# Feature 128 of the first up-projection: a fourth TensorE product replaced by a ScalarE start of the sum

## The edit

ScalarE now writes the term of feature 128 of slice s into PSUM (`extra`): each partition of `eb` holds the row of data, and the scale of the activation is that partition's weight `we`. TensorE adds its three products to it, without start=True, and the fourth product is gone. The row of data is broadcast to 128 partitions by a DMA from a scratch tensor; the weights are stored to a scratch tensor and loaded with four bytes a piece, high and low parts added on GpSimd. In flip1 and flip2 start=True is given once per bank instead of once per 128 columns.

```diff
-EOW = 5 * TW
+EOW = 4 * TW
...
-    e_dram = nc.dram_tensor("e_scratch", [2, B * K2, N1], fp32).ap()
+    e_dram = nc.dram_tensor("e_scratch", [B * K2, N1], fp32).ap()
+    we_dram = nc.dram_tensor("we_scratch", [NF, 2, PT], fp32).ap()
...
-    W1e = at("W1e", o1 + 32 * KB, [PT, F], f32r)
+
+    we_parts = at("we_parts", o1 + 32 * KB, [PT, NF, 2], fp32)
+    we = at("we", o1 + 32 * KB + 256, [PT, NF], fp32)
...
+    eb = at("eb", o3 + 16 * KB, [PT, 2, TW], fp32)
...
-            sp.wait_ge(ul_ready, 2)
-            for part in range(2):
-                sp.dma_start(e_dram[part, 0:two, :], f32(e_hl[0:two, part, 0, :])).then_inc(e_stored, 16)
-                sp.dma_start(e_dram[part, two:two + B, :], f32(e_hl[0:B, part, 1, :])).then_inc(e_stored, 16)
-            sp.wait_ge(e_stored, 64)
-            sp.wait_ge(e_zero, 1)
+            sp.wait_ge(u_ready, 2)
+            sp.dma_start(e_dram[0:two, :], e_row[0:two, 0, :]).then_inc(e_stored, 16)
+            sp.dma_start(e_dram[two:two + B, :], e_row[0:B, 1, :]).then_inc(e_stored, 16)
+            sp.wait_ge(e_stored, 32)
 
             def load_e(t):
-                for p, part in ((0, 0), (PT // 4, 0), (PT // 2, 1)):
-                    src = e_dram[part:part + 1, NQ * t:NQ * (t + 1), :].rearrange("o q k -> o (q k)")
-                    sp.dma_start(f32(eo(t, 4)[p:p + 1, :]), src).then_inc(e_in[t % 2], 16)
-
+                src = e_dram[NQ * t:NQ * (t + 1), :].rearrange("q k -> (q k)").partition_broadcast(PT)
+                sp.dma_start(eb[:, t % 2, :], src).then_inc(e_in[t % 2], 16)
+
+
+            def load_we(n, a, b):
+                sp.wait_ge(w1l_ready, b // 2)
+                sp.dma_start(we_dram[a:b, :, :], f32(W1[0:1, a:b, 2:4, :])).then_inc(we_stored[n], 16)
+                sp.wait_ge(we_stored[n], 16)
+                sp.dma_start(we_parts[:, a:b, :], we_dram[a:b, :, :].rearrange("f k p -> p f k"),
+                             allow_slow_non_contiguous=True).then_inc(we_in[n], 16)
+
+            load_we(0, 0, LATE_F)
             load_e(0)
             load_e(1)
+            load_we(1, LATE_F, NF)
             for t in range(NT - 1):
                 if t + 2 < NT:
-                    sp.wait_ge(up_done, NF * (t + 1))
+                    sp.wait_ge(extra_ready, NF * (t + 1))
                     load_e(t + 2)
                 store(y_dram, t, t + 1, TW)
...
-                for p, part in ((0, 2), (32, 3), (64, 2)):
-                    row = f32(W1e[p:p + 1, :]).rearrange("p (f c) -> p f c", f=NF)[:, a:b, :]
-                    gp.dma_start(row, f32(W1[0:1, a:b, part, :])).then_inc(w1e_in, 16)
-                gp.wait_ge(w1e_in, 48 * (n + 1))
+                gp.wait_ge(we_stored[n], 16)
                 gp.memset(f32(W1[0:1, a:b, 2:4, :]), 0.0).then_inc(w1_ready, 1)
+                gp.wait_ge(we_in[n], 16)
+                gp.tensor_tensor(we[:, a:b], we_parts[:, a:b, 0], we_parts[:, a:b, 1], ALU.add).then_inc(we_ready, 1)
...
-                mm(o, W1[:, f, 0, :], eo(t, 0), start=True, stop=False)
-                mm(o, W1[:, f, 0, :], eo(t, 2), start=False, stop=False)
-                mm(o, W1[:, f, 1, :], eo(t, 0), start=False, stop=False)
-                mm(o, W1e[:, f * PT:(f + 1) * PT], eo(t, 4), start=False, stop=True).then_inc(up_done, 1)
+                pe.wait_ge(extra_ready, s + 1)
+                mm(o, W1[:, f, 0, :], eo(t, 0), start=False, stop=False, skip_group_check=True)
+                mm(o, W1[:, f, 0, :], eo(t, 2), start=False, stop=False, skip_group_check=True)
+                mm(o, W1[:, f, 1, :], eo(t, 0), start=False, stop=True, skip_group_check=True).then_inc(up_done, 1)
...
+            def extra(s):
+                t, f = s // NF, s % NF
+                if f == 0:
+                    act.wait_ge(e_in[t % 2], 16 * (t // 2 + 1))
+                if s == 0:
+                    act.wait_ge(we_ready, 1)
+                if s == LATE_F:
+                    act.wait_ge(we_ready, 2)
+                if s < 2 or (t < LAST and f == FLIP_AT[t]):
+                    act.wait_ge(eol_ready, t + 1 if s < 2 else t + 2)
+                if s >= 2:
+                    act.wait_ge(comb_ready, s - 1)
+                fn(PQ[:, s % 2, 0:TW], eb[:, t % 2, :], ACT.Copy, scale=we[:, f:f + 1]).then_inc(extra_ready, 1)
...
+            extra(0)
+            extra(1)
             copy_q(0)
             for s in range(S1):
                 t, f = s // NF, s % NF
                 flip_next = t < LAST and f == FLIP_AT[t] - 1
+                flip_after = t < LAST and f == FLIP_AT[t] - 2
                 if f == 2 and t:
                     y_plus(t - 1)
                 if not flip_next and s + 1 < S1:
                     copy_q(s + 1)
                 neg(s)
+                if s + 2 < S1 and not flip_after and not flip_next:
+                    extra(s + 2)
...
                 if flip_next and t:
                     eo_hi(t + 1)
                 if flip_next:
+                    extra(s + 1)
                     copy_q(s + 1)
+                    extra(s + 2)
```

More of the change, by code:

```diff
@@ L117, in program @@
     mcf = at("mcf", o6, [PT, 2 * PT], fp32)
-    e_hl = at("e_hl", o6 + 1024, [C47 // 2, 2, 2, N1], f32r)
+    e_row = at("e_row", o6 + 1024, [C47 // 2, 2, N1], fp32)
     warm = at("warm", o6 + 2048, [PT, 1], fp32)
@@ L138, in program @@
         w1_done, w1h_ready, w1l_ready = sem("w1_done"), sem("w1h_ready"), sem("w1l_ready")
-        w1e_in, w1_ready, w2_ready = sem("w1e_in"), sem("w1_ready"), sem("w2_ready")
+        we_stored, we_in = [[sem(f"{name}{n}") for n in range(2)] for name in ("we_stored", "we_in")]
+        we_ready = sem("we_ready")
+        w1_ready, w2_ready = sem("w1_ready"), sem("w2_ready")
         raw_free, w3_stored, w4_stored, stage_ready = sem("raw_free"), sem("w3_stored"), sem("w4_stored"), sem("stage_ready")
@@ L144, in program @@
         f1_done, t1a_ready, t1b_ready = sem("f1_done"), sem("t1a_ready"), sem("t1b_ready")
-        u_done, uh_ready, ul_ready = sem("u_done"), sem("uh_ready"), sem("ul_ready")
-        e_zero, e_stored, e_in = sem("e_zero"), sem("e_stored"), [sem("e_in0"), sem("e_in1")]
+        u_done, u_ready = sem("u_done"), sem("u_ready")
+        e_stored, e_in = sem("e_stored"), [sem("e_in0"), sem("e_in1")]
+        extra_ready = sem("extra_ready")
         f2_done, eoh_ready, eol_ready = sem("f2_done"), sem("eoh_ready"), sem("eol_ready")
@@ L300, in _ @@
             gp.dma_start(alpha_sb[:, :], alpha).then_inc(alpha_in, 16)
[L301 to L304, removed]
             W2_LOADS = NF * D // 512
@@ L443, in flip1 @@
                         o = PQ[:, c % 2, k * PT:(k + 1) * PT]
-                        ins = mm(o, xr[:, c % XS, k * PT:(k + 1) * PT], m47[:, :], start=True, stop=True)
+                        ins = mm(o, xr[:, c % XS, k * PT:(k + 1) * PT], m47[:, :], start=k % XH == 0, stop=True,
+                                 skip_group_check=True)
                     ins.then_inc(f1_done, 1)
@@ L493, in flip2 @@
                     for n, (c, cs) in enumerate(parts):
-                        ins = mm(o, T1[:, c, :], m64[cs], start=n == 0, stop=n == len(parts) - 1)
+                        ins = mm(o, T1[:, c, :], m64[cs], start=q % (NQ // 2) == 0 and n == 0, stop=n == len(parts) - 1,
+                                 skip_group_check=True)
                 ins.then_inc(f2_done, 1)
@@ L505, in up1 @@
                     pe.wait_ge(eol_ready, t + 1)
-                    pe.wait_ge(e_in[t % 2], 48 * (t // 2 + 1))
                 if s >= 2:
@@ L666, in _ @@
                     for n, (r, o) in enumerate(U_PARTS):
-                        fn(e_hl[0:r, 0, n, :], ACC[0:r, 0, o:o + N1], ACT.Copy).then_inc(uh_ready, 1)
+                        fn(e_row[0:r, n, :], ACC[0:r, 0, o:o + N1], ACT.Copy).then_inc(u_ready, 1)
                 t1_copy(c)
@@ L813, in _ @@
                     w1_lo(c - 2)
[L814 to L817, removed]
                 t1_copy(c)
```

## What the kernel has to compute

```python
X = np.fft.fft(np.fft.fft(x, axis=1), axis=2).real      # (2, 3008, 256)
h = X @ w_in                                            # first block, (6016, 2048)
g = np.where(h > 0, h, np.exp(np.minimum(h, 0)) - 1)
y = g @ w_out                                           # (6016, 256)
h = y @ w_in2                                           # second block
out = (np.maximum(h, 0) + alpha * np.minimum(h, 0)) @ w_out2
```

## Where the time went without the edit

| | before |
|---|---|
| time, median of 3 runs (range) | 984.11 us (982.59 to 984.53) |
| the profiled execution: its time, its span | 983.52 us, 981.7 us |
| TensorE matmul busy in the span | 964.7 us (98%), 4,466 instructions |
| VectorE, ScalarE, GpSimd busy | 784.3, 621.1, 165.3 us |
| from 200 to 280 us: TensorE, VectorE, ScalarE busy | 80.00, 67.59, 63.01 of 80 us |
| from 500 to 980 us: the same | 475.17, 385.04, 258.82 of 480 us |
| TensorE granted clock, 200 to 280 us | 1.00 (2.4 GHz) |

### One profiled run, no edit

The page is one execution under the profiler, slowest core; times in us unless marked ns, Lnnn a source line. Parts: engine busy times, 40 slices in busy tenths (PEclk is TensorE's granted clock), DMA queues, the critical chain, the costliest instruction groups (busy, mean ns, idle before and its releaser), DMA issues.

```text
span 981.7 us, 12208 instructions
## 1 busy us (share of the span) xinstructions
PE 964.7 (98%) x4466; PEld 800.9 (82%) x4466; DVE 784.3 (80%) x879; ACT 621.1 (63%) x808; POOL 165.3 (17%) x186
## 2 busy tenths in 40 slices
PE   7999999999999999999999999999999999999997
PEld 5877888888888888888888888888888888888886
DVE  3369997897887998889788788788878878877765
ACT  2358887887887787777755556555555555655453
POOL 3357431231321651017100000000000000000000
PEclk9999999999999999999999999999999999999999
DMA  8501030210211345321310110011011011000101
GB/s 235 161 22 55 1 140 1 97 43 1 97 44 75 108 165 208 153 90 72 108 38 1 44 44 0 1 44 43 1 44 43 0 38 44 1 1 1 43 1 43
DMA packets 11031, 57.69 MB, mean 59 GB/s; under 512 B 1706, under 2 KB 2410, under 8 KB 7388
## 3 DMA queue, kind: packets, MB, share of 16 engines
q1 hardware_dynamic: 6188, 28.44, 8.3%
q0 software_dynamic: 4784, 28.48, 8.1%
HBM read 32.88 MB, written 24.01 MB: 58 GB/s over the span
## 4 chain that ended last, share of the span: by engine, by line
PE 58%; DVE 2%; issue 0%; ACT 0%; DVEq 0%; ACTq 0%
PE ACC L581 9%; PE ACC L583 9%; PE ACC L582 9%; PE PQ L533 8%; PE PQ L535 8%; PE PQ L534 8%; PE ACC L551 2%; PE ACC L556 2%; PE ACC L552 2%; DVE Gl L865 1%; PE PQ L514 0%; PE PQ L515 0%; PE PQ L516 0%; PE PQ L520 0%; PE PQ L519 0%
## 5 line engine op out<-in xcount | busy, mean ns | idle before, releaser
L551 PE MATMUL ACC<-Gh,W 128*128 128x512 f32 x372 | 144.9, 389 | 2.5 <-DVE Gl L865 2.4
L552 PE MATMUL ACC<-Gl,W 128*128 128x512 f32 x372 | 143.7, 386 | 0.0
L865 DVE SCALAR_TENSOR_TENSOR Gl<-G,Gh 128x1024 fp32r<-128x1024 f32 (+1 forms) x96 | 121.9, 1270 | 26.9 <-ACT Gh L687 26.2
L867 DVE TENSOR_TENSOR Gl<-G,Gh 128x1024 fp32r<-128x1024 f32 (+1 forms) x96 | 115.2, 1200 | 17.4 <-ACT Gh L689 17.0
L842 DVE SCALAR_TENSOR_TENSOR G<-H,G 128x1024 f32<-128x1024 f32 (+1 forms) x96 | 126.8, 1321 | 0.6 <-ACT G L708 0.6
L581 PE MATMUL ACC<-Gh,W 128*128 128x512 f32 x324 | 124.8, 385 | 2.1 <-DVE Gl L867 2.1
L689 ACT ACTIVATE Gh<-G 128x1024 fp32r<-128x1024 f32 (+1 forms) x96 | 100.3, 1045 | 39.6 <-DVE G L857 34.7
L583 PE MATMUL ACC<-Gh,W 128*128 128x512 f32 x324 | 124.5, 384 | 0.0
L582 PE MATMUL ACC<-Gl,W 128*128 128x512 f32 x324 | 124.5, 384 | 0.0
L857 DVE SCALAR_TENSOR_TENSOR G<-H,G 128x1024 f32<-128x1024 f32 (+1 forms) x96 | 115.5, 1203 | 3.3
L556 PE MATMUL ACC<-Gh,W 128*128 128x512 f32 x372 | 113.4, 386 | 0.0
(11 more groups left out here) (116 smaller groups left out, 1795.9 us busy)
## 6 DMA issues: line engine op xcount, KB each, us to landing
w_scratch<-stage POOLq DMA_DIRECT2D x4, 1792.0 KB, 7.2
xr<-in_x SPq DMA_DIRECT2D x16, 384.0 KB, 4.0
raw<-in_w POOLq DMA_DIRECT2D x24, 256.0 KB, 4.5
W3a<-w_scratch POOLq DMA_DIRECT2D x3, 1792.0 KB, 12.0
y_scratch<-y_st SPq DMA_DIRECT2D x5, 1024.0 KB, 3.9
y_in<-y_scratch SPq DMA_DIRECT2D x5, 1024.0 KB, 4.8
out_y<-y_st SPq DMA_DIRECT2D x5, 1024.0 KB, 3.9
w_scratch<-stage POOLq DMA_DIRECT2D x4, 1024.0 KB, 4.9
```

The source lines that it names most:

```text
L551: mm(o, W2[:, f, 0, sl], Gh[:, j, c:c + w], start=f == 0, stop=False)
L552: mm(o, W2[:, f, 0, sl], Gl[:, j, c:c + w], start=False, stop=False)
L865: stt(Gl[:, j, 0:n], G[:, j, 0:n], bias, f32(Gh[:, j, 0:n]), ALU.add, ALU.subtract).then_inc(lo_ready, 1)
```

## Measured

New time over old: 0.9964, so close to no change.

| | before | after |
|---|---|---|
| time, median (range, runs) | 983.67 us (982.27 to 984.84, 11) | 979.50 us (978.11 to 982.47, 11) |
| ratio | | 0.9964 (0.9951 to 0.9976) |
| profiled execution: time, span | 983.52, 981.7 us | 978.80, 976.7 us |
| TensorE matmul instructions | 4,466 | 4,370 |
| 200 to 280 us: TensorE, VectorE, ScalarE busy | 80.00, 67.59, 63.01 us | 78.76, 69.49, 75.92 us |

A forecast was written before the change was run, and what follows sets the result against it. The prediction took TensorE to set the pace in the first block: 984.1 - 21.8 (removed products) + 1 (slices delayed) + 1 (start) + 0.5 (load) = about 965 us, 8 times in 10 between 960 and 977 us.

The forecast's parts named there:

- 96 x 0.227 = 21.8 us of TensorE time, all on the path: First block: one matrix product of 19 removed in each of 96 slices, 0.227 us each, saves 21.8 us.
- Its delay of the hi part by 0.5 us uses up most of the slack: First-block slices: ScalarE's new operation delays the hi part 0.5 us, using most of the Gl part's slack; 1 us lost.
- It still fits, with only 0.14 us to spare: First block: ScalarE's slice becomes about 3.94 us with the new operation, against the new 4.08 us slice.
- About 1 us lost at the start: Block start: the two first ScalarE operations stand behind the late folds, ahead of products beginning at 57.48; about 1 us lost.
- half a microsecond for the load of small pieces: Start: transposing load of 3,072 four-byte pieces begins near 43 us at the earliest, landing by 57 uncertain; 0.5 us on average.
- TensorE should not wait for: First block: the new operation of slice s+2 stands about two microseconds ahead of the products adding to it, so no wait.
- The strongest way to the other side: First block: ScalarE's extra 0.6 us not overlapped, 4.4 us a slice, load 5 us late: about 997 us; chance of slower 0.09.

## Afterwards

### Why the forecast of 965 us was wrong

The direction was right and the size was not: 4.2 us gained where 19 were forecast. Two terms of the sum failed. The main cause, 7.9 of the 15.1 us that are missing (19.3 less 4.2), is that TensorE was not the limit everywhere: one product less in each of 96 slices, counted as 21.8 us, gave 13.9 when ScalarE's new operation was left out too and nothing was paid for it (970.9 us). The second cause, 7.2 us, is the new operation, which costs 9.7 us where 2.5 were taken off for it, its start and its loads. With the same work but the operation moved one place, behind the one that makes Gh, 5.6 of the 9.7 us came back (975.0 us). So a large part of its price, more than half by the medians, is the place that delays Gh and Gl, for which TensorE waits in the end.

- "96 x 0.227 = 21.8 us of TensorE time, all on the path." This step failed, by 7.9 us. One product less, with nothing paid for it, gave 13.9 us; one product more than before cost 16.4. An ordinary slice did follow TensorE (4.31 us with 19 products, 4.08 with 18), but three kinds of slice did not. The slice in which y is copied out of PSUM rose from 4.44 to 4.67 to 5.15 us without the new operation. The slice of the next tile's transform and the one behind it gave 0.23 us for two products, because the first waits for EO, which ScalarE and VectorE make from the result of the transform. And in tiles 1 and 6, where GpSimd splits weights and y, single slices of 4.4 to 5.5 us remained, so that these tiles gave 1.1 and 0.8 us instead of 3.6 and 3.4. There VectorE's operations on two tiles in SBUF took 1.5 to 2.2 us beside GpSimd's instead of 1.1 to 1.2. In tile 1 this is seen to cost: in two profiled executions whose code is the same up to there, one slice takes 9.88 and 11.21 us, with an operation of VectorE's at 1.23 us in the one and 2.19 beside GpSimd's in the other. In tile 6 it is not shown: with GpSimd's splits doubled that tile was no longer, and the 2.3 us came behind it.
- "Its delay of the hi part by 0.5 us uses up most of the slack, so some slices will lose a tenth or two: 1 us." This step failed too; the mechanism was right and the term several times too small. The operation costs 9.7 us at the median, or 8.4 between executions in which TensorE's clock was the same. In the profiled executions 3.1 us of this stand in the ordinary slices of tiles 2 to 5, mostly as tenths, 1.8 in their slices with the copies of y, where ScalarE and VectorE each have 1.0 and 1.2 us more to do, 0.7 at their transforms and 1.5 in tile 1. With the copies cut to 32 columns after four tiles the changed kernel gained 4.0 us, and with the operation over half of the columns 5.6 us (974.9 us).
- "It still fits, with only 0.14 us to spare." This held for the ordinary slice: with the operation moved one place these slices take 4.08 us, TensorE's own time. It held because two errors cancel. The new operation was put at 0.5 us from start to start, after a copy without a scale held in memory, and took 0.61. On the other side the step from the exponential to the copy of Q went into the sum at 1.04 us, as it stood ahead of a wait in the kernel before (248.07 less 247.03), and is 0.95 where nothing is waited for. So ScalarE needs about 3.95 us of 4.08, as forecast; the 4.09 from one copy of Q to the next contain a short wait for TensorE. What failed is to have stopped there, at the ordinary slice. The Trainium skill, ScalarE: Activation LUTs, section "What ACT_TABLE_LOAD costs", states 186 ns and 0.833 ns a column for the operation with immediates, about 93 ns more for each operand of one value a partition, and an overlap of about 93 ns. By it the new operation, an estimate, has 705 ns and 612 from start to start. The trace agrees, with 683 and 610.
- "About 1 us lost at the start", and half a microsecond for the load of small pieces. The load was in time: it was issued at 46.83 us, and GpSimd added its parts at 50.63 us, while the first new operation ran at 56.32. The first product of P waited 0.57 us and the second slice began 0.6 us later after the first than before. Here the forecast was near enough.
- "TensorE should not wait for" the new operation. After tile 1 that held: its matmuls waited for it three times, all before 71 us, 1.5 us together.
- The strongest way to the other side, 4.4 us a slice, did not come in this order; with the operation behind the exponential slices of 4.4 us alternated with 4.1 and the kernel took 986.3 us, 2.8 more than before.

The parts add up so: 21.8 us of TensorE time, less 7.9 that the slices of the borders and of the first and last tile did not give, less 9.7 for the operation, is 4.2, the measured gain. The last two are differences of measured gains, each uncertain by 1.2 to 1.5 us, so which of the two is the larger is not certain; by executions with TensorE's clock at 1.000 alone the product fell short by 8.9 us and the operation by 5.9. They are also not independent: with 19 products a slice the same operation cost 5.8 us and not 9.7.

What the change could have given: with four changes of order (the operation behind Gh's, the copies of y by halves with TensorE's products in the same order, EO's split ahead of the activation, the second start of a sum behind the first copy of Q) it took 972.2 us, 12.4 us under the kernel before. The same changes without the operation gained 15.3 us, so that in the right order it costs 2.9 us. What each of the last three changes gave by itself was not measured.

### What to carry to other kernels

When work moves from the engine that sets the pace to one that has slack, add up the receiver's slice from start to start with the dearest form of the new operation, and do it for the fullest slice, the one with the once-a-tile copies, not only for the ordinary one. If the two engines come out close, the place of the new operation in its queue decides: put it behind whatever feeds the next engine, and no later than its reader can bear; here three places gave -4.2, -9.7 and +2.8 us. And a product taken from an engine that is busy 98% of the time isn't worth its full time: time the kernel with it simply left out, and with one more, before anything is built for it (-13.9 and +16.4 us here, for 21.8 by the count).

### What the hardware showed besides

TensorE's granted clock fell in some executions near the end and not in others, of the same kernel. The stretches of the changed kernel's profiled execution (us, busy time and number of each engine, then the granted clock):

```profile
965.00:966.80 1.80, 1.18 (x6) 1.05 (x7) 1.65 (x2) 0.55 (x1) 0.00 (x0) 0.99 0.00 0
966.80:970.20 3.40, 3.40 (x11) 2.92 (x10) 0.00 (x0) 0.00 (x0) 0.00 (x0) 0.50 0.00 0
970.20:972.00 1.80, 1.80 (x11) 1.61 (x9) 0.56 (x1) 0.78 (x2) 0.00 (x0) 1.00 0.00 0
```

and of the kernel before's:

```profile
973.00:977.00 4.00, 4.00 (x22) 3.57 (x20) 0.76 (x2) 0.79 (x2) 0.00 (x0) 1.00 0.00 0
```

In both TensorE had stood idle for 2.12 us just before, waiting for the last Gl; in one the clock then went to half, 1.2 GHz, and products of 512 columns came every 0.42 us instead of 0.23, in the other it stayed at 2.4 GHz. This is the 1.6 us by which the last part of the changed kernel was longer; the other kernels too took about 503.5 us for that part without the fall and 505.0 to 505.2 with it, all but the one with GpSimd's splits doubled. It comes with and without the change about as often: of the executions of the kernel before that ran beside the other kernels, 13 with a mean clock of 1.000 took 983.1 us on average and 22 with less took 984.5; of the changed kernel 4 took 978.5 and 7 took 980.8. The Trainium skill, TensorE: Matmul & The Clock Gate, section "Part 1: The HAM clock gate (the "warmup" mystery)", names these two levels and no others for a core alone, and says that the moment at which the clock rises differs from run to run. The rows agree with the two levels; what they show to differ between executions is whether the clock falls at all.

VectorE's operations with two inputs in SBUF stretched beside GpSimd's (1.08 to 2.20 us), and those with an input in PSUM did not (0.69 us, with or without GpSimd at work). The Trainium skill, SBUF — State Buffer, section "Who interferes with whom", says that a VectorE instruction with two SBUF inputs contends with a GpSimd instruction that reads SBUF, and that the second to start waits for the first; the 2.20 us agree roughly: 1.25 us until GpSimd's operation ends, and 0.95 more, near the 1.08 us that the work takes alone. Which of the two started first decides: in two kernels of the same code up to there, VectorE's operation took 1.23 us and GpSimd's 2.24 where VectorE's began 0.13 us before it, and 2.19 and 1.27 where it began 0.17 us after it.
